# Windowed attention on one Trainium2 core: turns of four units instead of two

**Profiler page.** The page is one execution under the profiler, slowest core; times in us unless marked ns, Lnnn a source line. Parts: engine busy times, 40 slices in busy tenths (PEclk is TensorE's granted clock), DMA queues, the critical chain, the costliest instruction groups (busy, mean ns, idle before and its releaser), DMA issues.

```text
span 785.5 us, 14362 instructions
## 1 busy us (share of the span) xinstructions
PE 780.9 (99%) x4738; PEld 749.5 (95%) x4738; DVE 493.0 (63%) x1063; ACT 340.9 (43%) x733; POOL 551.1 (70%) x515
## 2 busy tenths in 40 slices
PE   9999999999999999999999999999999999999998
PEld 8777779999999999999999999999999999999998
DVE  6896687513533633624888858458568569777752
ACT  5576785423521531532453427317327327323320
POOL 3489898698894795689499648938938948943330
PEclk9999999999999999999999999999999999999999
DMA  8943565967675666566178993482482482458883
GB/s 308 376 138 118 194 225 197 374 232 298 227 305 201 224 244 239 189 257 256 74 290 326 369 379 127 131 281 92 144 276 83 150 278 77 130 178 294 267 252 116
DMA packets 70764, 175.12 MB, mean 223 GB/s; under 512 B 8080, under 2 KB 23584, under 8 KB 70688
## 3 DMA queue, kind: packets, MB, share of 16 engines
q1 hardware_dynamic: 68176, 168.74, 60.1%
q10 hardware_dynamic: 2448, 5.38, 2.0%
q0 software_dynamic: 64, 0.03, 0.1%
HBM read 115.89 MB, written 58.22 MB: 222 GB/s over the span
## 4 chain that ended last, share of the span: by engine, by line
PE 98%; POOL 1%; ACT 0%; DVE 0%; issue 0%; ACTq 0%
PE bank L50 30%; PE bank L52 30%; PE bank L51 30%; PE bank L627 3%; PE bank L637 3%; PE bank L656 3%; PE bank L243 1%; POOL pr L513 1%; PE bank L257 0%; ACT pr L520 0%; POOL bl L1455 0%; ACT pt L537 0%; DVE end L2577 0%; DVE rden L589 0%; DVE blank L2936 0%
## 5 line engine op out<-in xcount | busy, mean ns | idle before, releaser
L50 PE MATMUL bank<-bh,ah 128*128 128x384 f32 x672 | 225.3, 335 | 0.0
L52 PE MATMUL bank<-bh,al 128*128 128x384 f32 x672 | 224.6, 334 | 0.0
L51 PE MATMUL bank<-bl,ah 128*128 128x384 f32 x672 | 224.5, 334 | 0.0
L50 PEld LDWEIGHTS bank<-bh,ah 128*128 128x128 f32 x672 | 126.2, 188 | 1.1 <-issue 0.6
L51 PEld LDWEIGHTS bank<-bl,ah 128*128 128x128 f32 x672 | 126.2, 188 | 0.0
L52 PEld LDWEIGHTS bank<-bh,al 128*128 128x128 f32 x672 | 126.2, 188 | 0.0
L50 PE MATMUL bank<-sh,ah 128*128 128x384 f32 (+1 forms) x340 | 113.2, 333 | 0.0
L52 PE MATMUL bank<-sh,al 128*128 128x384 f32 (+1 forms) x340 | 113.1, 333 | 0.0
L51 PE MATMUL bank<-sl,ah 128*128 128x384 f32 (+1 forms) x340 | 113.1, 333 | 0.0
L50 PE MATMUL bank<-hh,w2h 128*128 128x384 f32 x256 | 85.5, 334 | 0.0
L51 PE MATMUL bank<-hl,w2h 128*128 128x384 f32 x256 | 85.5, 334 | 0.0
(11 more groups left out here) (195 smaller groups left out, 1601.2 us busy)
## 6 DMA issues: line engine op xcount, KB each, us to landing
raw<-weights SPq DMA_DIRECT2D x56, 512.0 KB, 3.7
splits<-ah SPq DMA_DIRECT2D x28, 896.0 KB, 4.1
splits<-al SPq DMA_DIRECT2D x28, 896.0 KB, 6.4
ah<-splits SPq DMA_DIRECT2D x96, 256.0 KB, 4.1
al<-splits SPq DMA_DIRECT2D x96, 256.0 KB, 5.0
k<-k SPq DMA_DIRECT2D x8, 704.0 KB, 6.7
v<-v SPq DMA_DIRECT2D x8, 704.0 KB, 4.3
ah<-splits SPq DMA_DIRECT2D x32, 128.0 KB, 4.3
```

What stands on the lines that cost most here:

```text
L50: nc.tensor.matmul(out, wh, xh, start=start, stop=False, skip_group_check=adds_on)
L51: nc.tensor.matmul(out, wh, xl, start=False, stop=False, skip_group_check=adds_on)
L52: return nc.tensor.matmul(out, wl, xh, start=False, stop=stop, skip_group_check=adds_on)
```

**Starting point.**

| quantity | value |
|---|---|
| device time, median of 3 | 787.88 us |
| span of the profiled execution | 785.5 us |
| TensorE matmul busy | 780.9 us (99%) |
| TensorE weight load busy | 749.5 us (95%) |
| VectorE, ScalarE, GpSimd busy | 493.0, 340.9, 551.1 us |
| 20 to 160 us: TensorE, VectorE, ScalarE, GpSimd busy | 139.8, 105.3, 91.3, 112.4 of 140 us |
| 100 to 120 us: the same | 19.77, 16.29, 17.89, 18.75 of 20 us |
| share of the chain that ended last, TensorE | 98% |

**Task.**

```python
# attention, B=2, H=8, S=768, D=64, n_global=8, n_local=96
scores = q @ k.T / sqrt(D) + bias             # bias: -slope[h] * distance
scores = where(is_global | is_local, scores, -1e9)
a = exp(scores - max(scores)); a = a / (sum(a) + 1e-9)
x = (a @ v), heads side by side               # [1536, 512]
# mixture of 4 experts
x = sum_e p[:, e] * (relu(x @ w1[e]) @ w2[e])
# gated part
out = ((x @ m_w1) * (x @ m_w2)) @ m_w3 @ m_w_out
```

**Patch.** The turns go over groups of four units instead of couples. TensorE's list in a turn becomes: scores of four units (two groups ahead), values of four units, transposes of two, fold steps, transposes of two. The probability buffers go from six to eight, the buffers of transposed probabilities from two to four. The fold's raw tiles 2 and 3 move into memory of the dense stage's operands. The output uses one PSUM bank instead of two, and the transposes use a third one from unit 28 on. The splits for the dense stage are placed anew among the turns.

```diff
-NS = 6
+NS = 8
+GROUP = PER_OUT
+GROUPS = UNITS // GROUP
+FOLD_STEPS = {-2: 3, -1: 3, 0: 4, 1: 4, 2: 4, 3: 4, 4: 4, 5: 4}
+THREE_BANKS = (max(FOLD_STEPS) + 2) * GROUP
...
-        self.pt = [sb(f"pt{s}", [P, 2 * WIN]) for s in range(2)]
-        self.ps_s, self.ps_t, self.ps_o = bank[0:4], bank[4:6], bank[6:8]
+        self.pt = [sb(f"pt{s}", [P, 2 * WIN]) for s in range(GROUP)]
+        self.ps_s, self.ps_t, self.ps_o = bank[0:4], (bank[4], bank[5], bank[7]), bank[6]
...
+    def scalar(self, act, g):
+        u, turned = GROUP * (g + 2), GROUP * (g + 1)
+        if u < UNITS:
+            for i in range(3):
+                self.exponentials(act, u + i)
+        if 0 <= turned < UNITS:
+            self.copy_even(act, turned)
+        if u < UNITS:
+            self.exponentials(act, u + 3)
+        if 0 <= turned < UNITS:
+            self.copy_even(act, turned + 2)
...
+    def vector(self, dve, g, bias):
+        c, u, turned = 2 * (g + 2), GROUP * (g + 2), GROUP * (g + 1)
+        if u < UNITS:
+            for i in range(3):
+                self.bias_and_max(dve, u + i)
+            self.reciprocals(dve, c)
+            self.bias_and_max(dve, u + 3)
+        bias()
+        if g >= 0:
             self.outputs(dve, g)
+        if 0 <= turned < UNITS:
+            self.copy_odd(dve, turned + 1)
+        if u < UNITS:
+            self.reciprocals(dve, c + 1)
+        if 0 <= turned < UNITS:
+            self.copy_odd(dve, turned + 3)
...
     def turn_over(self, pe, u):
         pe.wait_ge(self.normed, u + 1)
-        if u >= 2:
-            pe.wait_ge(self.odd_copied if u % 2 else self.even_copied, u // 2)
+        if u == THREE_BANKS + 2:
+            pe.wait_ge(self.copied_out, KF)
+        elif u >= 2:
+            self.wait_copied(pe, u - 3 if u > THREE_BANKS else u - 2)
...
@@ the lists of the engines: GpSimd @@
+                for g in turns:
+                    windows.normalize(pool, 2 * g + 4)
+                    if g in (0, 2):
+                        fold.low_tile(pool, nc.gpsimd, KF - 2 + g // 2)
+                    if g == 6:
                         pool.wait_ge(windows.x_out, OUTS0)
                         dense.sum_t1(pool, nc.gpsimd)
+                    if g == 7:
                         dense.b_split_low(pool, nc.gpsimd, B11, 0)
+                    if g == 8:
                         dense.sum_t2(pool, nc.gpsimd, 0)
+                    if g == 9:
                         dense.b_split_low(pool, nc.gpsimd, T1, 0)
+                    windows.normalize(pool, 2 * g + 5)
...
@@ VectorE @@
+                for g in turns:
+                    def bias():
+                        if g <= 0:
+                            setup.bias_of(dve, 2 * g + 6)
+                            setup.bias_of(dve, 2 * g + 7)
+                    windows.vector(dve, g, bias)
...
@@ TensorE @@
-                for m in range(STEPS_A_TURN):
+                for m in range(FIRST_STEPS):
                     fold.later_step(pe, m)
-                for c in turns:
-                    if c < -1:
-                        pe.wait_ge(fold.staged, 2 * (c + 4))
-                    windows.next_scores(pe, c)
-                    if c < folded_by:
-                        for m in range(STEPS_A_TURN):
-                            fold.later_step(pe, KF + STEPS_A_TURN * c + m)
-                    if c == COUPLES - 3:
+                m = FIRST_STEPS
+                for g in turns:
+                    windows.next_scores(pe, g)
+                    if g == GROUPS - 2:
                         pe.wait_ge(windows.maxed, UNITS - 2)
                         dense.product1(pe, 0)
-                    if c == COUPLES - 2:
+                    if g == GROUPS - 1:
                         dense.product6(pe, 0)
-                    if c == COUPLES - 1:
+                    windows.attend_group(pe, g)
+                    if g == -1:
+                        for _ in range(2):
+                            fold.later_step(pe, m)
+                            m += 1
+                    windows.turn_two(pe, GROUP * (g + 1))
+                    for _ in range(FOLD_STEPS.get(g, 0) - (2 if g == -1 else 0)):
+                        fold.later_step(pe, m)
+                        m += 1
+                    if g == GROUPS - 2:
                         pe.wait_ge(windows.maxed, UNITS)
                         dense.product5(pe, 0)
-                    windows.tensor(pe, c)
+                    windows.turn_two(pe, GROUP * (g + 1) + 2)
```

More of the change, by code:

```diff
@@ L105, in __init__ @@
         self.mt_raw = [sb(f"fold_mt_raw{s}", F32, F, lay[f"fold_mt_raw{s}"]) for s in range(2)]
-        self.mt_raw += [at(nc, f"fold_mt_raw{s}", [P, F]) for s in range(2, 4)]
+        self.mt_raw += [sb(f"fold_mt_raw{s}", F32, F, lay[f"fold_mt_raw{s}"]) for s in range(2, 4)]
         self.stage = [at(nc, f"fold_stage{s}", [P, PIECE]) for s in range(self.WIDE)]
@@ L330, in __init__ @@
         self.tmp = [sb(f"bias_tmp{i}", [P, CELLS], I32 if i < 2 else F32) for i in range(7)] + [dist, keep]
-        sb("bias_spare", [P, CELLS])
+        sb("bias_spare", [P, NS * 2 * WIN - 7 * CELLS])
         self.blank_ready = sem("blank_ready")
@@ L504, in load_v, with normalize @@
         sp.dma_start(self.v[s][:, :], self.v2[rows, :]).then_inc(self.v_loaded[s], 16)
[L506 to L513, removed]
+    def normalize(self, pool, c):
+        if c >= COUPLES:
+            return
+        for u in (2 * c, 2 * c + 1):
+            w, r = self.width(u), u % 2 * 2
+            pool.wait_ge(self.inverted, c + 1)
+            probs = self.pr[u % NS][:, 0:2 * w].rearrange("p (h k) -> p h k", h=2)
+            scale = self.rden[c % (NS // 2)][:, r:r + 2].rearrange("p (h k) -> p h k", k=1).to_broadcast([P, 2, w])
+            self.nc.gpsimd.tensor_tensor(probs, probs, scale, ALU.mult).then_inc(self.normed, 1)
     def exponentials(self, act, u):
@@ L522, in exponentials, with turned_in, copy_even, copy_odd @@
         last.then_inc(self.exped, 1)
[L524 to L543, removed]
+    def scalar(self, act, g):
[9 more added lines that the diff above has]
+            self.copy_even(act, turned + 2)
+    def turned_in(self, u):
+        return self.ps_t[(u - THREE_BANKS) % 3 if u >= THREE_BANKS else u % 2]
+    def copy_even(self, act, u):
+        w = 2 * self.width(u)
+        if u >= GROUP:
+            act.wait_ge(self.attended, u - GROUP + 1)
+        act.wait_ge(self.turned, u + 1)
+        self.nc.scalar.activation(self.pt[u % GROUP][:, 0:w], self.turned_in(u)[:, 0:w],
+                                  ACT.Copy).then_inc(self.even_copied, 1)
+    def copy_odd(self, dve, u):
+        if u >= GROUP:
+            dve.wait_ge(self.attended, u - GROUP + 1)
+        dve.wait_ge(self.turned, u + 1)
+        self.nc.vector.tensor_copy(self.pt[u % GROUP][:, :], self.turned_in(u)[:, :]).then_inc(self.odd_copied, 1)
+    def wait_copied(self, eng, u):
+        eng.wait_ge(self.odd_copied if u % 2 else self.even_copied, u // 2 + 1)
     def outputs(self, dve, g):
@@ L553, in outputs @@
                 last = self.nc.vector.tensor_copy(self.x0[:, to:to + (end - start) * P],
-                                                  self.ps_out(g)[:, start % PER_OUT * P:(start % PER_OUT + end - start) * P])
+                                                  self.ps_o[:, start % PER_OUT * P:(start % PER_OUT + end - start) * P])
                 start = end
@@ L558, in outputs @@
                 dve.wait_ge(self.x_stored[g % 2], 16 * ((g - OUTS0) // 2))
-            last = self.nc.vector.tensor_copy(self.x_stage[g % 2][:, :], self.ps_out(g)[:, :])
+            last = self.nc.vector.tensor_copy(self.x_stage[g % 2][:, :], self.ps_o[:, :])
         last.then_inc(self.x_out, 1)
@@ L594, in small_terms @@
         dve.wait_ge(self.summed, NS // 2)
[L596 to L606, removed]
-            self.outputs(dve, g)
[L608 to L614, removed]
+    def vector(self, dve, g, bias):
[7 more added lines that the diff above has]
+        if g >= 0:
+            self.outputs(dve, g)
+        if 0 <= turned < UNITS:
[4 more added lines that the diff above has]
+            self.copy_odd(dve, turned + 3)
     def scores(self, pe, c):
@@ L632, in turn_over @@
         pe.wait_ge(self.normed, u + 1)
-        if u >= 2:
-            pe.wait_ge(self.odd_copied if u % 2 else self.even_copied, u // 2)
+        if u == THREE_BANKS + 2:
+            pe.wait_ge(self.copied_out, KF)
+        elif u >= 2:
+            self.wait_copied(pe, u - 3 if u > THREE_BANKS else u - 2)
         for m in range(2 * self.width(u) // P):
             cols = slice(m * P, (m + 1) * P)
-            last = self.nc.tensor.transpose(self.ps_t[u % 2][:, cols], self.pr[u % NS][:, cols],
+            last = self.nc.tensor.transpose(self.turned_in(u)[:, cols], self.pr[u % NS][:, cols],
                                             self.setup.ident[:, :])
@@ L645, in attend @@
             pe.wait_ge(self.v_loaded[s], 16 * (seg // 2 + 1))
```

(82 more changed lines are left out.)

**Predicted.** TensorE was taken to set the time, so the length of its own blocks counts. Savings of 6.9 us less waits of 3.5 and 1.6 give 1.8 us off 787.9: 786.1 us, range 783.2 to 788.8.

**After the run.** New time over old: 1.0241, so slower.

The changed kernel takes 806.98 us (median of five, 805.64 to 807.48) beside 787.88 us for the kernel before; the ratio is 1.0241, with a 95% interval of 1.0230 to 1.0252. It is 19.1 us slower. The profiled execution has a span of 805.1 us. TensorE's mean granted clock is 0.989 in it, where it was 1.00.

The account below looks back on a forecast made before the run.

Parts of the forecast that it names:

- what the prediction took off for waits: Attention stage: two waits give back part of the gain, 3.5 us at the start and 1.6 us over five late turns.
- the first stall: Stage start: unit 3's transposes wait for VectorE's copy of unit 1, put at 41 to 44 us; 3.5 us lost.
- The sum: TensorE's blocks in the attention stage: 4.8 us from scores and values, 1.2 from fold, 0.9 from late transposes, 6.9 saved.
- the fixed parts of the forecast: Overhead at each TensorE block's start: 0.22 us for scores, about 0.18 for values, about 0.2 for fold.
- The late turns: Turns without fold steps: TensorE 5.4 us, ScalarE 5.7, GpSimd 5.6; about five transpose blocks joined there save 0.9 us.
- The upper case of the prediction: VectorE's queue blocks TensorE 6 us at the first two turns and late turns lose 3 us, giving 790.0 us.
- The late stall: Five late turns without fold steps: ScalarE and GpSimd need longer than TensorE, a transpose waits for a copy; 1.6 us lost.

Follow-up runs that it names:

- the best version: The changed kernel with q and k loaded ahead of v, lists reordered, one bias table a turn, T2's low part by VectorE, B21's by GpSimd: 784.31 us.

**Why the prediction was wrong.**

The forecast was 786.1 us (783.2 to 788.8), 1.8 us faster. The change made the kernel 19.1 us slower, 806.98 against 787.88 us. **The main cause is new waits of TensorE: 19.0 us in the attention stage, where there had been 0.2 us, and with them stretches at half the clock that cost 8.1 us more.** The grouping saved about 7 us against both. In round numbers, 18.8 + 8.1 - 7 is 19.9 us, beside 19.6 us by the spans. The step that failed is what the prediction took off for waits, 3.5 us at the start and 1.6 us late, 5.1 us in all: it had no wait for loads, sized the first stall too small, and gave a wait no price beyond its length.

**The gain was sized rightly in total, in part by luck.** The sum had 6.9 us for fewer and longer blocks, from a fixed part of 0.18 to 0.22 us a block. In a kernel with the same grouping and the same time as before (787.78 us), TensorE waited 7.0 us instead of 0.2, so its own work had become 6.8 us shorter; by line, scores, values and transposes took 69.0 instead of 75.2 us. Its parts were wrong, and cancelled. A turn with fold steps came down from 9.0 to 8.04 us, where the fixed parts of the forecast (two of scores and values, one of the fold) make 0.6: between transposes and fold matmuls there is no fixed part at all (twelve fold matmuls in 2.75 us right behind transposes, against 2 x 1.60 us between scores and values). The late turns, counted at 0.4 us and more each, gained nothing in time: even in the best version they took 6.1 and 6.2 us, against 5.9 for two couples, and 5.7 us without the waits of 0.44 and 0.54 us in them.

**A wait was missing from the sum: k.** The prediction followed the waits among the compute engines and left SyncE's queue out. The scores now run up to two groups ahead of the values, and the loads of q and k stood in the queue behind a load of v that waits for values. TensorE waited for k 2.38, 1.09 and 4.34 us, 7.8 in all. With only these loads put ahead of v the kernel took 800.16 instead of 806.98 us; in the best version, putting the old order back cost 8.9 us; in the kernel before, whose scores run three couples ahead, the new order changed nothing (787.95 against 787.75 us). In waits it is the largest item, just ahead of the stall of the first turns (7.7 us, below), whose repair brought as much.

**The price of a wait was wrong.** Each microsecond of waiting was counted as one. Five of the waits, of 2.33 to 4.34 us, were followed by 3 to 4 us at the lower clock, where scores of four units took 3.16 instead of 2.00 us; in all 77.1 us for scores, values and transposes, against 69.0 at the full clock. With small fills put ahead of a copy in the kernel before, one wait of 5.05 us cost 7.5 us, while five short ones, 3.25 us together, cost 3.4 us with the clock at 1.00.

**The stall of the first turns was named rightly and made too small.** Forecast: VectorE's copy of unit 1 at 41 to 44 us and 3.5 us lost. Measured: the copy at 42.03 us and a wait of 2.33 us for it; one of 2.24 us just before, for ScalarE's copy of unit 0 behind three units' exponentials, which the forecast did not have; and another of 3.17 us in the next turn, 7.7 in all. The next turn too makes tables of two heads ahead of its copy, and one table instruction in it took 2.58 us instead of 0.42, beside a low part of 2.41 us that GpSimd was making (51.67 and 51.56 us). With the tables moved out of the way of the copies the kernel took 799.71 instead of 806.98 us. The upper case of the prediction, 6 us there and 3 us late for 790.0 us, was near in these waits and still too low: it had neither k nor the clock.

**The late stall was too small.** Forecast 1.6 us over five turns, from ScalarE's and GpSimd's load in turns without fold steps; measured 3.5 us: 2.40 and 0.76 us for GpSimd, 0.35 us for a low part. The forecast's own terms add up to more than it took: eight exponentials at 0.49, two copies at 0.6 and a split of 0.83 are 5.95 us and not 5.7, and four products at 1.05 with 1.8 are 6.0 and not 5.6 (less where units are narrow), against 5.4 us of TensorE. Yet the longest wait was one of place: it came at the head of turn 6, where ScalarE made splits for the dense stage ahead of the exponentials. With these moved, on top of the loads and the tables, the wait was 0.77 instead of 2.41 us; the time was 1.5 us lower, which is not clear of noise.

**What the change can bring.** With q and k loaded ahead of v, the bias tables of at most one head between a turn's first and last copy, and the splits behind the exponentials, the same grouping takes 784.31 us, 0.9964 of the kernel before (0.9950 to 0.9978). It keeps 3.4 of the 7 us (the kernel before took 787.69 us beside it); the waits it has left come to 3.7 us, half of them for ScalarE's copies in the late turns. How much of these could still go was not tried.

**What to carry to other kernels.**

When a pipeline is made deeper or its turns longer, walk through every queue again, the load queue first: a load that waits for the late end of the pipeline holds back all that stand behind it for the early end. Where several engines share short turns, fusing turns moves each copy behind more work of its engine, so place the copy that frees a bank first and one-time work last. Count a wait of TensorE of more than 2 us at its length and one and a half to two and a half us on top (8.1 us over five waits here, 2.4 us on one of 5.05 us), though some cost nothing more; count short ones that stand apart at their length.

**What the runs showed of the hardware.**

The fixed part of a block belongs to changes of the form of the matmul. Scores use 64 of the rows, values 64 of the columns, transposes and fold the whole array; each change among the three forms cost 0.15 to 0.22 us, the ones between transposes and fold none. The weight loads of the kernel after show the difference: behind values the first load of the transposes comes after an idle gap, behind transposes that of the fold comes while they still run (they end at 83.13 us).

```profile
82.04 0.86 PEld L652 LDWEIGHTS bank<-ident,pr 128*128 128x128 f32 x8 [0.17 <-issue]
82.86 0.19 PEld L50 LDWEIGHTS bank<-fold_wo_h,fold_mt_h 128*128 128x128 f32 x1
```

The Trainium skill ("TensorEngine Tiling (Array Packing)", key properties) says that a change of tiling mode drains the engine; the trace agrees.

A wait does not always bring the clock down. In the kernel after, waits of 2.33 us and more did. In versions of it, waits of 2.1 to 2.4 us went either way: with the loads of q and k put first the clock fell after waits of 2.41 and 2.10 us, with the tables moved as well it did not after 2.41 and 2.11 us, and of two versions with the same wait of 2.21 us it fell in one. Waits below 1.2 us that stood alone never did it, but four of 1.82, 0.29, 1.15 and 0.85 us within some 13 us did (granted clock 0.65 and 0.50 at 70 to 74 us, with the loads and the tables moved).

The bias tables of one head took VectorE 0.42 and 0.28 us when GpSimd was idle, and up to 1.26 and 1.13 us among GpSimd's products; beside its longer instructions of 1.9 to 2.5 us single ones took 2.05, 2.43 and 2.58 us. Four tiny gate products took 0.42 us with GpSimd idle and 3.11 us beside its work. The Trainium skill ("SBUF — State Buffer", "Who interferes with whom") says that a VectorE instruction with two inputs in SBUF contends with GpSimd's reads; the traces agree. Two lines of the timeline of a version with five heads' tables ahead of the turns, before GpSimd's products and among them:

```profile
27.78 0.28 DVE L423 SCALAR_TENSOR_TENSOR bias<-bias_dist,bias_keep 128x128 f32<-128x128 f32 x1
...
59.06 1.12 DVE L423 SCALAR_TENSOR_TENSOR bias<-bias_dist,bias_keep 128x128 f32<-128x128 f32 x1
```
